# First batch of an attention and mixture-of-experts kernel: a fourth value buffer, another order of loads and turns, and operand sums split by halves

## What was changed

A fourth value buffer is laid where `s_hi1` and `s_lo1` come to stand later, so unit 3 no longer reuses unit 1's. The loads are ordered anew: q and k of units 2 and 3 and the first weights come ahead of later values. On TensorE unit 1's q is turned ahead of unit 0's scores, with 6 and 12 filler matmuls in place of 14 and 16; unit 4's q and k are turned inside the loop over the first batch's units; and every step of units 4 to 7 comes three places earlier. The sums `t_two`, `t3` and `t4` of the first pass and their high and low parts are made in two halves: one from unit 2's columns as soon as those are there, the other after unit 3. The orders on ScalarE and VectorE follow. In the later passes VectorE's low part for the sixth product of a new pass is made in the new quad, behind its first addition. The computed values are the same, and no matmul of the computation is added or left out.

```diff
-WARMUPS = (19, 14, 16)
+WARMUPS = (19, 6, 12)
...
-        q_ps = [po_ps if u == 1 or u >= PAIRS else qk_ps for u in range(UNITS)]
-        k_ps = [xt_ps if u == 0 else po_ps if u >= PAIRS else qk_ps for u in range(UNITS)]
+        q_ps = [po_ps if u == 1 or u > PAIRS else qk_ps for u in range(UNITS)]
+        k_ps = [xt_ps if u == 0 else po_ps if u > PAIRS else qk_ps for u in range(UNITS)]
...
+        att = ExitStack()
+        v_bd3 = sb("v_bd3", [P, NC, P + 2], scope=att)
+        att.close()
+        s_hi.append(sb("s_hi1", [P, PRODUCTS, 2, P], F32R))
+        s_lo.append(sb("s_lo1", [P, PRODUCTS, 2, P], F32R))
...
-        V_PLACE = [0, 1, 2, 1, 0, 0, 0, 0]
+        V_PLACE = [0, 1, 2, 3, 0, 0, 0, 0]
...
-            return (0, 2, 3, 1, 5, 6, 4)[i] if p == 0 else i
+            return (0, 2, 3, 1, 4, 5, 6)[i] if p == 0 else i
+
+        T_EARLY = (1, 2, 6, 4, 5)
...
-        W2_SPLIT = {6: (0, 0), 9: (0, 1), 22: (1, 0), 26: (1, 1)}
-        UNIT_AT = {u: 8 * (u - PAIRS) for u in range(PAIRS, UNITS)}
-        TURN_Q = {max(at - 4, 0): u for u, at in UNIT_AT.items()}
-        TURN_K = {max(at - 1, 1): u for u, at in UNIT_AT.items()}
+        W2_SPLIT = {5: (0, 0), 8: (0, 1), 23: (1, 0), 26: (1, 1)}
+        UNIT_AT = {u: 8 * (u - PAIRS) - 3 for u in range(PAIRS, UNITS)}
+        TURN_Q = {at - 4: u for u, at in UNIT_AT.items() if u > PAIRS}
+        TURN_K = {at - 1: u for u, at in UNIT_AT.items() if u > PAIRS}
         SCORES = {at + 3: u for u, at in UNIT_AT.items()}
-        EXPS = {at + 5: u for u, at in UNIT_AT.items()}
+        EXPS = {at + 4: u for u, at in UNIT_AT.items()}
...
             load_qk(0)
             load_qk(1)
             load_v(0)
+            load_qk(2)
             load_v(1)
-            load_qk(2)
+            load_qk(3)
+            load_w1(0)
             load_v(2)
-            load_w1(0)
-            load_qk(3)
             load_v(3)
             load_qk(4)
             load_v(4)
             sp.dma_start(gate[:, :, 0:EA], domain_probs.rearrange("(t p) e -> p t e", p=P)).then_inc(small_loaded, 16)
             sp.dma_start(wg[:], w_gate.rearrange("(c p) e -> p c e", p=P)).then_inc(small_loaded, 16)
             load_w1(1)
+            load_qk(5)
             load_w2(0)
-            load_qk(5)
             load_w1(2)
             load_qk(6)
             load_v(5)
+            load_w1(3)
             load_w2(1)
-            load_w1(3)
             load_qk(7)
             load_v(6)
+            load_v(7)
             load_w1(4)
-            load_v(7)
             load_w1(5)
             load_w2(2)
...
+            def sum_t2(p, c=None, done=t_summed):
                 pool.wait_ge(t_summed, 4 * p + 1)
-                pool.tensor_tensor(out=as_block(t_two[:]), in0=block_of(p % B, 1, 1), in1=as_block(t_one[:]),
-                                   op=ALU.subtract).then_inc(t_summed, 1)
-
-            def sum_t3(p):
-
-                b = p % B
+                pool.tensor_tensor(out=one_of(as_block(t_two[:]), c), in0=one_of(block_of(p % B, 1, 1), c),
+                                   in1=one_of(as_block(t_one[:]), c), op=ALU.subtract).then_inc(done, 1)
...
+            def sum_t4(p, c=None, done=t_summed):
+
+                old = one_of(block_of(p % B, 1, 0), c)
+                if c == 0:
+                    pool.wait_ge(t_early_lo, 1)
+                    pool.wait_ge(t_early_summed, 1)
+                else:
+                    pool.wait_ge(t_lo_ready, PRODUCTS * p + t_place(p, 1) + 1)
+                    pool.wait_ge(t_summed, 4 * p + 2)
+                pool.tensor_tensor(out=old, in0=old, in1=one_of(as_block(t_two[:]), c),
+                                   op=ALU.subtract).then_inc(done, 1)
...
             share_v(0)
             share_v(1)
+            sum_s(0)
+            pool.wait_ge(s_summed, 1)
             share_v(2)
-            sum_s(0)
+            share_v(3)
             pool.wait_ge(x_taken, 2)
             sum_t1(0)
             pool.wait_ge(t_summed, 1)
-            share_v(3)
             share_v(4)
+            pool.wait_ge(x_taken, 3)
+            sum_t2(0, 0, t_early_summed)
+            sum_t3(0, 0, t_early_summed)
+            sum_t4(0, 0, t_early_summed)
             pool.wait_ge(x_taken, PAIRS)
-            sum_t2(0)
-            sum_t3(0)
-            sum_t4(0)
+            sum_t2(0, 1)
+            sum_t3(0, 1)
+            sum_t4(0, 1)
...
             turn_q(0)
             turn_k(0)
+            turn_q(1)
             keep_busy(WARMUPS[1])
             scores(0)
-            turn_q(1)
             turn_k(1)
...
             for u in range(PAIRS):
                 turn_probs(u)
-                if u + 2 < PAIRS:
+                if u + 2 <= PAIRS:
                     turn_k(u + 2)
                 attend(u)
                 if u + 2 < PAIRS:
                     scores(u + 2)
-                if u + 3 < PAIRS:
-                    turn_q(u + 3)
                 if u == PAIRS - 1:
                     product(0, 0)
                 turn_x(u)
+                if u + 3 <= PAIRS:
+                    turn_q(u + 3)
...
+            def split_t_early(i):
+
+                act.wait_ge(x_taken, 3)
+                if i in (2, 4, 5):
+                    act.wait_ge(t_early_summed, {2: 1, 4: 2, 5: 3}[i])
+                act.activation(as_block(t_hi[:, i, :, :])[:, 0:1], t_source(0, i)[:, 0:1], ACT.Copy).then_inc(t_early_hi, 1)
+
+            def split_t_late(i):
+
+                act.wait_ge(x_taken, PAIRS)
+                if i in (2, 4, 5):
+                    act.wait_ge(t_summed, {2: 2, 4: 3, 5: 4}[i])
+                act.activation(as_block(t_hi[:, i, :, :])[:, 1:2], t_source(0, i)[:, 1:2], ACT.Copy).then_inc(t_hi_ready, 1)
...
                 copy_probs(u)
-                if u + 2 < PAIRS:
+                if u + 2 <= PAIRS:
                     copy_k(u + 2)
                 if u + 1 < PAIRS:
                     exps(u + 1)
+                if u == 1:
+                    split_s(0)
                 if u == 2:
-                    split_s(0)
                     split_t(0, 0)
+                    split_t(0, 3)
                 if u == 3:
-                    split_t(0, 3)
+                    for i in T_EARLY:
+                        split_t_early(i)
                     keep_part(0, 0)
-                if u + 3 < PAIRS:
+                take_x(u)
+                if u + 3 <= PAIRS:
                     copy_q(u + 3)
...
+                if place < 3:
+                    split_t_late((4, 5, 6)[place])
+                if place in EXPS:
+                    exps(EXPS[place])
...
             for u in range(PAIRS):
-                if u + 2 < PAIRS:
+                if u + 2 <= PAIRS:
                     copy_k(u + 2)
+                if u == 3:
+                    split_t_early(1)
                 scale_x(u)
                 if u + 2 < PAIRS:
                     shift(u + 2)
+                if u == 1:
+                    split_s(0)
                 if u == 2:
-                    split_s(0)
                     split_t(0, 0)
                     split_t(0, 3)
+            for i in T_EARLY[1:]:
+                split_t_early(i)
 
             def beside(place):
                 if place in TURN_K:
...
                 if place in ATTEND:
                     scale_x(ATTEND[place])
 
-            split_t(0, 1)
+            split_t_late(1)
+            split_t_late(2)
...
+                if place in (1, 2, 3):
+                    split_t_late((4, 5, 6)[place - 1])
+                if i == 3 and quad > 0:
+                    split_s(quad + 1)
                 if i == 4 and quad >= 0:
-                    split_s(quad + 1)
+                    if quad == 0:
+                        split_s(1)
...
+                if new_tokens:
+                    split_t(pass_of(quad // QUADS), PRODUCTS - 2)
...
-                next_tokens(quad, 5)
```

More of the change, by code:

```diff
@@ L104, in build @@
         t_lo = sb("t_lo", [P, PRODUCTS, 2, TH], F32R)
-        s_hi = [sb(f"s_hi{i}", [P, PRODUCTS, 2, P], F32R) for i in range(2)]
-        s_lo = [sb(f"s_lo{i}", [P, PRODUCTS, 2, P], F32R) for i in range(2)]
+        s_hi, s_lo = [sb("s_hi0", [P, PRODUCTS, 2, P], F32R)], [sb("s_lo0", [P, PRODUCTS, 2, P], F32R)]
+        att = ExitStack()
[3 more added lines that the diff above has]
+        s_lo.append(sb("s_lo1", [P, PRODUCTS, 2, P], F32R))
         w1_raw = sb("w1_raw", [P, PRODUCTS + 1, 2, P])
@@ L143, in build @@
         q_t.append(sb("q_t1", [P, S], scope=att))
-        v_bd += [sb(f"v_bd{i}", [P, NC, P + 2], scope=att) for i in (1, 2)]
+        v_bd += [sb(f"v_bd{i}", [P, NC, P + 2], scope=att) for i in (1, 2)] + [v_bd3]
         probs.append(sb("probs1", [P, ST, 2, KEYS], scope=att))
@@ L183, in build @@
         k_loaded = [sem(f"k_loaded{i}") for i in range(2)]
-        v_loaded = [sem(f"v_loaded{i}") for i in range(3)]
-        v_run_loaded = [[sem(f"v_run_loaded{i}_{hh}") for hh in range(2)] for i in range(3)]
+        v_loaded = [sem(f"v_loaded{i}") for i in range(4)]
```

(76 more changed lines are left out.)

## The program it belongs to

```python
for c in range(nc):                        # 24 chunks
    q_c = q[:, :, c_start:c_end]
    k_full = np.concatenate([mem_k, k[:, :, l_start:r_end]], axis=2)
    v_full = np.concatenate([mem_v, v[:, :, l_start:r_end]], axis=2)
    scores = scale * np.matmul(q_c, k_full.transpose(0, 1, 3, 2))
    a = np.exp(scores - np.max(scores, axis=-1, keepdims=True))
    a = a / (np.sum(a, axis=-1, keepdims=True) + 1e-09)
    out[:, :, c_start:c_end] = np.matmul(a, v_full)
...
# first mixture, x: (1536, 512), F = 1024; p: rows of domain_probs over their sum
for e in range(4):
    out += p[:, e:e + 1] * (np.maximum(x @ w1[e], 0.0) @ w2[e])
...
# second mixture: P from exp(x @ w_gate - max), 8 rounds of row and column scaling
for e in range(8):
    out += P[:, e:e + 1] * (np.maximum(x @ w1[e], 0.0) @ w2[e])
```

## The kernel as it stood

| | |
|---|---|
| median of 3 runs | 1617.7 us (1614.46 to 1619.38) |
| the profiled execution's own time | 1616.35 us |
| its span in the trace | 1614.6 us |
| TensorE (PE) busy | 1589.4 us, 98% |
| VectorE (DVE) busy | 904.0 us, 56% |
| ScalarE (ACT) busy | 679.2 us, 42% |
| GpSimd (POOL) busy | 657.7 us, 41% |
| HBM | 71 GB/s over the span |

### Its profile

One profiled execution on the slowest core, in us unless ns is written; L12 is line 12 of the kernel. 1 busy time (PEld: TensorE's weight loads), 2 busy tenths in 40 slices (PEclk: granted clock), 3 DMA queues, 4 the chain that ended last, 5 costly groups with the idle time before them and its releaser, 6 DMA issues.

```text
span 1614.6 us, 22238 instructions
## 1 busy us (share of the span) xinstructions
PE 1589.4 (98%) x9076; PEld 1437.3 (89%) x9076; DVE 904.0 (56%) x1341; ACT 679.2 (42%) x1051; POOL 657.7 (41%) x529
## 2 busy tenths in 40 slices
PE   8799999999999999999999999999999999999999
PEld 7678898989998989989999899998999989999897
DVE  5746555664545574865554555557555455554553
ACT  4634443443434453344343443444434344343441
POOL 4534335342343552433434334444343433434331
PEclk9999999999999999999999999999999999999999
DMA  7622122121122221122212212122321221212221
GB/s 141 138 73 78 61 84 66 53 92 43 63 66 65 80 66 53 53 66 79 66 53 91 66 53 91 53 65 66 118 66 53 92 66 53 92 53 66 67 77 40
DMA packets 150230, 115.55 MB, mean 72 GB/s; under 512 B 22632, under 2 KB 120936, under 8 KB 150128
## 3 DMA queue, kind: packets, MB, share of 16 engines
q1 hardware_dynamic: 150128, 114.13, 23.6%
HBM read 110.96 MB, written 3.15 MB: 71 GB/s over the span
## 4 chain that ended last, share of the span: by engine, by line
PE 91%; DVE 3%; issue 2%; ACT 2%; DMA 0%; SPq 0%; POOL 0%; DVEq 0%; POOLq 0%; ACTq 0%
PE banks L576 29%; PE banks L578 29%; PE banks L577 29%; DVE s_lo L991 1%; PE banks L663 1%; DVE banks L1004 1%; PE banks L513 1%; PE banks L557 1%; ACT h_hi L831 1%; PE banks L501 1%; DVE t_lo L996 0%; DMA v_bd<-in_v 0%; PE banks L529 0%; PE banks L669 0%; ACT part L827 0%
## 5 line engine op out<-in xcount | busy, mean ns | idle before, releaser
L457 POOL TENSOR_TENSOR w_lo<-w_raw,w_hi 128x1024 fp32r<-128x1024 f32 x96 | 313.5, 3266 | 733.6 <-ACT w_hi L810 733.6
L576 PE MATMUL banks<-t_lo,s_hi 128*128 128x384 f32 x1344 | 456.8, 340 | 5.6 <-ACT part L827 2.9
L578 PE MATMUL banks<-t_hi,s_lo 128*128 128x384 f32 x1344 | 452.5, 337 | 0.0
L577 PE MATMUL banks<-t_hi,s_hi 128*128 128x384 f32 x1344 | 452.0, 336 | 0.0
L576 PE MATMUL banks<-w_lo,h_hi 128*128 128x512 f32 x1152 | 449.8, 390 | 0.0
L577 PE MATMUL banks<-w_hi,h_hi 128*128 128x512 f32 x1152 | 448.8, 390 | 0.0
L578 PE MATMUL banks<-w_hi,h_lo 128*128 128x512 f32 x1152 | 448.5, 389 | 0.0
L827 ACT ACTIVATE part<-banks 128x384 f32<-128x384 f32 x384 | 188.5, 492 | 597.9 <-PE banks L578 597.5
L1004 DVE TENSOR_TENSOR banks<-banks,part 128x384 f32<-128x384 f32 x384 | 206.6, 560 | 301.7 <-ACT part L827 171.4
L831 ACT ACTIVATE h_hi<-banks 128x384 fp32r<-128x384 f32 x384 | 186.4, 492 | 259.1 <-DVE banks L1004 259.1
L1026 DVE SCALAR_TENSOR_TENSOR rows<-banks,gate,rows 128x512 f32<-128x512 f32 x258 | 188.9, 748 | 172.5 <-PE banks L578 172.5
(11 more groups left out here) (93 smaller groups left out, 665.3 us busy)
## 6 DMA issues: line engine op xcount, KB each, us to landing
w_raw<-in_moe_w SPq DMA_DIRECT2D x192, 256.0 KB, 3.1
w_raw<-in_moe_w SPq DMA_DIRECT2D x48, 1024.0 KB, 5.4
q_in<-in_q SPq DMA_DIRECT2D x8, 384.0 KB, 5.3
k_in<-in_k SPq DMA_DIRECT2D x8, 384.0 KB
out_x<-rows SPq DMA_DIRECT2D x12, 256.0 KB, 2.9
v_bd<-in_v SPq DMA_DIRECT2D x16, 184.0 KB, 4.7
v_bd<-in_mem_v SPq DMA_DIRECT2D x16, 48.0 KB
v_bd<-in_v SPq DMA_DIRECT2D x32, 4.0 KB, 4.2
```

The costliest lines, as they stand in the source:

```text
L457: pool.tensor_tensor(out=w2_lo[at][:, fs, :], in0=w2_raw[:, fs, :], in1=w2_hi[at][:, fs, :].bitcast(F32), op=ALU.subtract).then_inc(w2_lo_ ...
L576: pe.matmul(out_, lhs_hi, rhs_lo, start=start, stop=False, skip_group_check=chained)
L577: pe.matmul(out_, lhs_hi, rhs_hi, start=False, stop=False, skip_group_check=chained)
L578: return pe.matmul(out_, lhs_lo, rhs_hi, start=False, stop=stop, skip_group_check=chained)
```

## On the chip

About level: a run takes 0.29% less time than it did.

The changed kernel took 1612.11 us in the median of 20 runs (1608.79 to 1617.88), the kernel before 1617.26 us in its 20 (1612.75 to 1621.4): ratio 0.9971, 95% interval 0.9963 to 0.998. The experiments further down were timed in three later series, each with the kernel before run beside them; its median there was 1616.65, 1615.75 and 1616.35 us. So the ratios compare best, and a difference between medians of two series can be off by about 1 us. The span of the profiled execution is 1608.4 us, against 1614.6 us.

A forecast was written before the change was run, and what follows sets the result against it. TensorE, busy 98%, was taken as the bound, leaving only its idle or slow-clocked time, nearly all in the first 140 us. Terms 4.5 + 2 + 2 = 8.5 us gave 1609.2 us, eight times in ten 1603 to 1616.

The forecast's parts named there:

- 4.5 us of idle time between 40 and 60 us: First batch, 40 to 60 us: TensorE's 7.5 us idle falls to about 3, a gain of 4.5 us.
- 2 us ahead of that: Between 20 and 30 us and in the start, with 12 fillers fewer: about 2 us won.
- 2 us from moving units 4 to 7 forward: Units 4 to 7 three places earlier: 1 us won at 130 us and 1 us of clock.
- the later passes stay as they are, within 0.5 us: Passes after the first: no change expected, within 0.5 us.
- the mechanism: Around 45 to 59 us: fourth buffer starts loads some 8 us earlier, copies finish sooner, half of each sum is done beforehand.
- the way to the other side: Early q/k loads delay values; units 4 to 7 meet four exponential waits of about 1.5 us: 1622 us; slower given 0.09.
- Units 4 to 7 three places earlier win 1 us: Second batch's steps moved forward: 1 us won at 130 us, besides 1 us of clock.

## Afterwards

### Why the prediction was right in time and wrong in its path

The forecast was 8.5 us less, within 1603 to 1616 us: 4.5 us of idle time between 40 and 60 us, 2 us ahead of that, 2 us from moving units 4 to 7 forward, nothing from the later passes. The measured medians differ by 5.1 us (1617.26 to 1612.11 us), ratio 0.9971. That the time fell into the range was luck: nearly all of the gain came from the part that was held to be worth nothing.

**The main cause** of the measured gain is one line of VectorE's order in the later passes, which the forecast held to be worth nothing ("the later passes stay as they are, within 0.5 us"). With that line alone the old kernel took 1613.32 us, ratio 0.9974, 4.2 us less (2.3 to 6.1); with that line alone undone, the changed kernel took 1617.11 us and all the gain was gone. At the start of each new pass VectorE of the old kernel computed a low part of the tokens ahead of the first addition to a product. Beside a GpSimd operation this low part took 2.50 us where it takes 0.95 us otherwise, and through VectorE, ScalarE's hidden block and ScalarE's copy it reached TensorE as three waits of 0.83, 0.81 and 0.81 us. The profile's total of waits for the whole span had them (2.9 us for the part copies, in five). They were missed because the forecast looked at TensorE's 98% and at the first 140 us alone. Fourteen traces give 3.3 us from the end of the second batch's attention to the end of the program, 2.6 us of it idle time of TensorE; the other 0.7 us are open.

**The first batch: idle time was to fall, and did not.** This is the step that failed. The forecast took the 7.5 us idle between 40 and 60 us down to 3 us, and 2 us more ahead of that. Idle between 40 and 60 us became 6.08 us. Up to the first product it went from 9.39 to 8.96 us, and from there to the end of the second batch's attention from 9.36 to 10.37 us. Two parts of the mechanism did come: the late load of unit 4's values is off the chain that ended last, and the wait of 2.18 us for the split sums is gone. But the buffer and the halves do not remove that wait alone. With both in place and units 4 to 7 not moved forward TensorE waited 2.39 us for a low part ahead of the second product; in the changed kernel unit 4's steps stand there. What was left out is the rest of the chain. Between 40 and 60 us 4.05 us are waits of the first batch's own scalings and copies (1.68, 0.95, 0.43 and 0.99 us) and 1.96 us a wait for unit 4's exponentials.

The waits for exponentials as a whole went from 3.5 to 6.6 us, three in either kernel. The units had been moved three places forward (their exponentials four), and ScalarE did its part copies, high parts of weights and hidden blocks ahead of the exponentials in program order. The forecast had named this as the way to the other side, with four waits of 1.5 us; the traces have three of 2.0 to 2.6 us. The test is direct: with nothing but the exponentials moved to the front of ScalarE's order the three waits fell to 0.58, 0.83 and 1.08 us, and the kernel took 1606.66 us, ratio 0.9939 (0.9925 to 0.9954). With the units not moved forward it took 1610.7 us, no slower than the changed kernel. "Units 4 to 7 three places earlier win 1 us" was wrong in sign or nil.

**The clock.** The profiled execution of the changed kernel passed the first batch at 1.00 of 2.4 GHz, and reached the end of the second batch's attention 4.6 us earlier than the old one, which had stretches at 0.83 to 0.85 (its matmuls there ran in part at the lower level, 1.2 GHz). That is not a lasting gain. The same first 145 us of program, in the kernel that differs only behind them, ran in another execution with 0.76, 0.90 and 0.83 in stretches from 40 to 70 us and reached that point at 143.63 us, 7.5 us later. The mean granted clock of whole executions did not rise either: 0.9934 over the changed kernel's 20, 0.9936 over the 77 of the kernel before in the later series. TensorE had waited just ahead of the two falls: the first group of slower matmuls stands at 44.85 us (six in 1.29 us, 0.88 us in the other execution), behind a wait of 1.95 us for unit 2's scaling, and the next at 61.87 us behind 1.95 us for exponentials. Another wait, of 0.90 us, lay within the first. The undisturbed execution had waits of 1.68, 0.95 and 1.96 us in the same places and did not fall, so the waits alone do not decide it. Twenty runs of the changed kernel spread over 9 us. Three loose estimates of what the first batch's part is worth at the median agree that it is small, where the forecast had 8.5 us. The changed kernel's ratio of 0.9971 beside the 0.9974 of the later passes' line alone leaves 0.5 us; 5.1 us less the 3.3 us of the later passes is 1.8 us; and the changed kernel without the later passes' line stands at 0.9999 of the old one (0.9985 to 1.0013), so 0.2 us, give or take 2.3 us.

**The parts of the first batch hang together.** The forecast added them up. On the old kernel the fourth buffer alone cost 4.5 us (ratio 1.0028): in part at least because GpSimd's copies of two units then ran in one stretch of 8.11 us across VectorE's low parts, which took 2.16 us in place of 0.95. Taken out of the changed kernel, the buffer cost 5 us (1617.2 us), because unit 4's q, turned in the loop now, is loaded behind the waiting values. The sums made whole again cost 4 us (1616.09 us; a part of it may be the clock's, 0.9922 in the mean against 0.9934), and the old order of loads 10 us (1622.03 us), with 2.92 us of wait for the last unit's values, which are needed earlier now. The 12 fillers fewer, and unit 4's turns in the loop, were worth nothing that could be measured (1610.47 us with the old fillers; for the turns 0.5 us in the trace, 1611.2 against 1610.7 us). So the first batch was rebuilt around a new arrangement that needs its buffer, its order of loads and, as far as the time shows, its halved sums, and as a whole ends little earlier than the old one.

### What to carry to other kernels

Sum up every wait of the bottleneck engine over the whole span before looking at the stretch where it idles most: at 98% busy three waits of 0.8 us were worth more than a rebuilt prologue. When an engine's steps are moved earlier, look at what stands ahead of their inputs in the other engines' program order; putting the exponentials first took 4.1 us off the waits for them, and 1.8 us off the trace, as other waits took some back (ratio 0.9971 to 0.9939, with a higher granted clock in those runs). Before a gain in one trace is believed, compare the granted clock and where the same work stood ahead of the edit. Idle time taken out ahead of a chain of engines does not add up: count what the next wait in the chain will take back.

### What the runs showed of the hardware

VectorE's operations with two inputs in SBUF lengthened beside GpSimd's: 128x768 from 0.95 to 2.16 us under the value copies, and from 0.95 to 2.50 us beside `w_lo`. The Trainium skill, "SBUF — State Buffer", section "Who interferes with whom", says that a VectorE instruction with two SBUF inputs contends with a GpSimd instruction that reads SBUF, one waiting for the other. The rows agree: the 2.50 us operation ended at 330.24 us, 0.8 us after GpSimd's operation ended at 329.43 us, so it seems to have done its own work once GpSimd let go. GpSimd's next operation (128x256), which started at 329.42 us, took 1.42 us where the same shape takes 0.72 us right behind it.

The granted clock in the first 150 us differed from execution to execution of the same instructions: 1.00 throughout in one, 0.76 to 0.90 in several stretches of another, at a price of 7.2 us of TensorE's busy time. In every profiled kernel of this study one or two stretches of 10 us between 370 and 400 us, and again between 610 and 650 us, also fell below 1.00 (0.52 to 0.95), though TensorE was busy 10.00 of 10.00 us there; no run here says why.
